# Attention, gated MLP and mixer on one core: all engine orders laid out anew

### Which function is being tuned?

```python
def reference(q, k, v, ...):
    # window attention, q, k, v: (4, 8, 576, 64)
    scores = scale * q @ k.T
    scores = where((rel >= 0) & (rel < 64), scores, -1e9)
    attn = exp(scores - max(scores)); attn = attn / (sum(attn) + 1e-09)
    x = heads_joined(attn @ v)                      # (4, 576, 512)
    # gated MLP
    h = maximum(x @ w_in, 0)                        # 1024 wide
    u, v = h[..., :512], h[..., 512:]
    v_n = (v - mean(v)) / sqrt(var(v) + 1e-06)
    v_s = einsum('ts,bsd->btd', w_spatial, v_n) + b_spatial[None, :, None]
    x = (u * v_s) @ w_out
    # mixer
    h = maximum(x.T @ w_tok1, 0) @ w_tok2           # over tokens, 576 -> 256 -> 576
    u = x + h.T
    return u + maximum(u @ w_ch1, 0) @ w_ch2        # 512 -> 1536 -> 512
```

### Which lines change?

Only the lists change: the order of the steps on each engine, and the order of the loads. No step is added or taken away, and the functions that carry them out are the same. The banks of PSUM follow from TensorE's list.

```diff
     PROLOGUE_PE = (
-        "Q0 K0 S0 S1 Q1 K1 S2 Q2 K2 T0 S3 T1 V0 S4 V1 T2 S5 T3 v0 + V2 V3 T4 T5 V4 V5 v1 Q3 K3 + Z4 S6 S7 v2 S8 + "
-        "u00 + u10 + T6 u20 T7 + V6 V7 u30 T8 + V8 v3 + w0 v4 + w1 u01 + w2 w3 u11 + w4 w5 u21 + u31 +").split()
+        "Q0 K0 Q1 S0 K1 S1 K2 S2 Q2 S3 T0 S4 T1 V0 V1 S5 T2 T3 V2 V3 T4 v0 T5 V4 V5 Q3 + K3 v1 Z4 S6 S7 + v2 + "
+        "u00 w0 + S8 T6 u10 + u20 T7 V6 + w1 V7 T8 w2 u30 V8 + v3 w3 w4 + v4 + u01 + u11 w5 + u21 + u31 +").split()
     FIRST_PE = (
-        "g00 + g10 + g20 + g30 + g01 + g11 S0 + g21 S1 + g31 S2 + y00 + T0 S3 y10 + T1 S4 y20 + y30 + y01 V0 V1 "
-        "T2 S5 T3 V2 + y11 V3 + t0 y21 T4 + t1 T5 y31 + a0 V4 t2 a1 V5 t3 S6 a2 t4 S7 a3 S8 a4 T6 b00 b10 b20 b30 "
-        "V6 b01 b11 T7 b21 b31 v0 V7 + T8 v1 V8 + v2 + v3 + v4 + u00 + u10 + u20 + u30 + u01 + u11 + u21 + u31 +").split()
+        "g00 + S0 S1 g10 + g20 + g30 + g01 + g11 + g21 + S2 T0 S3 g31 + y00 + y10 + S4 V0 y20 + y30 + S5 T1 T2 "
+        "y01 + y11 + t0 V1 y21 + y31 V2 T3 t1 + a0 a1 t2 t3 S6 T4 V3 S7 V4 t4 T5 a2 a3 a4 S8 V5 T6 v0 + b00 b10 "
+        "V6 T7 b20 b30 b01 b11 v1 T8 V7 + b21 V8 v2 + b31 v3 + v4 + u00 + u10 + u20 + u30 + u01 + u11 + u21 + u31 "
+        "+").split()
     LOOP_PE = (
-        "g00 S0 + S1 g10 + S2 g20 + g30 + g01 T0 S3 + T1 g11 + S4 g21 + V0 g31 + V1 y00 + T2 y10 + V2 y20 + T3 "
-        "y30 + y01 V3 + y11 T4 + t0 y21 V4 + t1 S5 y31 + a0 S6 S7 t2 a1 t3 T5 S8 a2 t4 a3 V5 T6 a4 T7 V6 V7 T8 "
-        "b00 b10 b20 b30 b01 b11 b21 b31 v0 + v1 V8 + v2 + v3 + v4 + u00 + u10 + u20 + u30 + u01 + u11 + u21 + "
-        "u31 +").split()
+        "g00 + S0 S1 g10 + g20 + g30 + g01 + S2 T0 g11 + S3 T1 g21 + g31 + y00 + y10 + y20 S4 V0 T2 S5 V1 V2 + "
+        "y30 + y01 S6 T3 t0 t1 T4 S7 + y11 + y21 + y31 + V3 V4 t2 t3 T5 S8 t4 V5 T6 a0 a1 a2 a3 v0 a4 + V6 T7 b00 "
+        "b10 b20 T8 b30 b01 v1 V7 V8 + b11 b21 v2 + v3 + b31 v4 + u00 + u10 + u20 + u30 + u01 + u11 + u21 + u31 +").split()
     EPILOGUE_PE = (
-        "g00 + g10 + g20 + g30 + g01 + g11 + g21 + g31 + y00 + y10 + y20 + y30 + y01 + y11 + t0 y21 + t1 y31 + a0 "
-        "t2 a1 t3 a2 t4 a3 a4 H0 b00 b10 b20 b30 b01 b11 b21 b31 H1").split()
+        "g00 + g10 + g20 + g30 + g01 + g11 + g21 + g31 + y00 + y10 + y20 + y30 + y01 + t0 t1 y11 + y21 + y31 + a0 "
+        "t2 t3 a1 t4 a2 a3 a4 H0 H1 b00 b10 b20 b30 b01 b11 b21 b31").split()
     PROLOGUE_ACT = (
-        "qe0 e0 qe1 e1 qe2 e2 e3 o0 o1 e4 xh0 e5 vr0 o2 o3 xh1 o4 o5 xh2 qe3 vh0 vr1 ze4 e6 e7 vr2 e8 uu00 vh1 "
-        "uu10 uu20 o6 vh2 o7 xh3 uu30 o8 xh4 vr3 wh0 vr4 wh1 vh3 uu01 wh2 wh3 vh4 uu11 wh4 wh5 uu21 uu31").split()
+        "qe0 qe1 e0 e1 qe2 e2 e3 o0 e4 o1 xh0 e5 o2 o3 xh1 o4 o5 qe3 xh2 vr0 ze4 vr1 e6 vh0 e7 vr2 e8 wh0 uu00 o6 "
+        "uu10 wh1 o7 xh3 wh2 uu20 vh1 uu30 o8 xh4 wh3 vh2 vr3 wh4 vr4 uu01 wh5 vh3 uu11 vh4 uu21 uu31").split()
     FIRST_ACT = (
-        "gh00 gh10 gh20 gh30 gh01 e0 gh11 e1 yy00 e2 e3 yy10 yy20 e4 yy30 gh21 o0 gh31 o1 e5 yy01 o2 o3 yy11 th0 "
-        "yy21 th1 yy31 o4 th2 o5 th3 e6 th4 e7 ah0 ah1 e8 o6 o7 vr0 o8 vr1 vh0 vr2 vh1 vr3 vh2 vr4 uu00 vh3 uu10 "
+        "gh00 gh10 e0 gh20 gh30 e1 gh01 yy00 gh11 e2 gh21 yy10 o0 e3 yy20 gh31 yy30 e4 yy01 e5 o1 yy11 yy21 th0 "
+        "th1 o2 yy31 th2 o3 th3 e6 th4 o4 ah0 ah1 e7 o5 vr0 e8 o6 o7 vr1 o8 vh0 vh1 vr2 vh2 vr3 vr4 uu00 uu10 vh3 "
         "uu20 vh4 uu30 uu01 uu11 uu21 uu31").split()
     LOOP_ACT = (
-        "e0 gh00 e1 gh10 e2 gh20 gh30 e3 gh01 gh11 e4 o0 o1 gh21 gh31 yy00 yy10 o2 yy20 yy30 o3 yy01 yy11 th0 o4 "
-        "yy21 th1 e5 yy31 e6 th2 th3 e7 e8 th4 o5 ah0 ah1 o6 o7 vr0 o8 vr1 vh0 vr2 vh1 vr3 vh2 vr4 uu00 vh3 uu10 "
-        "uu20 vh4 uu30 uu01 uu11 uu21 uu31").split()
+        "e0 gh00 e1 gh10 gh20 gh30 gh01 e2 gh11 yy00 yy10 e3 gh21 o0 o1 e4 o2 gh31 yy20 yy30 th0 th1 yy01 e5 e6 "
+        "yy11 yy21 yy31 o3 o4 th2 th3 e7 o5 e8 th4 ah0 ah1 o6 vr0 o7 o8 vh0 vr1 vr2 vh1 vr3 vh2 vr4 vh3 uu00 uu10 "
+        "uu20 uu30 vh4 uu01 uu11 uu21 uu31").split()
     EPILOGUE_ACT = (
-        "gh00 wb0 gh10 wb1 gh20 wb2 gh30 wb3 gh01 gh11 gh21 gh31 yy00 wb4 yy10 wb5 yy20 wb6 yy30 wb7 yy01 yy11 "
-        "th0 yy21 th1 yy31 uf0 th2 wb8 th3 wb9 th4 ah0 ah1 H0 wb10 wb11 H1 wb12 wb13").split()
+        "gh00 wb0 gh10 gh20 wb1 gh30 gh01 gh11 wb2 wb3 yy00 gh21 gh31 yy10 wb4 yy20 yy30 wb5 yy01 wb6 th0 wb7 th1 "
+        "yy11 yy21 yy31 uf0 th2 th3 th4 wb8 ah0 wb9 ah1 wb10 H0 H1 wb11 wb12 wb13").split()
     PROLOGUE_DVE = (
-        "ke0 m0 m1 ke1 vo1 r0 m2 r1 ke2 vo2 c0 m3 r2 c1 m4 r3 hv0 hv1 hv2 hv3 m5 lv0 xl0 lv2 r4 r5 c2 c3 hu0 hu1 "
-        "hu2 hu3 vs0 vo3 c4 c5 xl1 vn0 xl2 ke3 vl0 vs1 m6 m7 vo4 vn1 m8 r6 r7 vs2 r8 vl1 c6 c7 vn2 vl2 c8 xl3 xl4 "
-        "vs3 wl0 vn3 vs4 wl1 vl3 vn4 wl2 wl3 vl4 kt0 wl4 wl5 kt1").split()
+        "ke0 m0 ke1 m1 r0 ke2 m2 vo1 r1 c0 m3 r2 hv0 hv1 m4 c1 lv0 r3 hv2 r4 m5 c2 c3 xl0 r5 vo2 c4 hv3 c5 lv2 "
+        "xl1 vo3 hu0 hu1 ke3 hu2 vs0 xl2 m6 vn0 hu3 m7 r6 vs1 vl0 r7 m8 c6 vs2 r8 c7 wl0 vo4 vn1 c8 xl3 vn2 wl1 "
+        "wl2 kt0 xl4 vl1 wl3 vl2 vs3 wl4 vs4 kt1 vn3 vn4 wl5 vl3 vl4").split()
     FIRST_DVE = (
-        "sa00 sm00 sa10 gl00 ho0 sm10 ho1 sa20 gl10 ho2 sm20 ho3 sa30 gl20 ha0 sm30 ha1 qt0 sa01 gl30 ha2 sm01 "
-        "qt1 gl01 sa11 m0 sm11 qt2 m1 sa21 gl11 r0 qt3 sa31 m2 r1 qt4 m3 r2 qt5 vo1 m4 r3 qt6 qt7 r4 qt8 c0 c1 "
-        "sm21 sm31 gl21 gl31 hb0 hb1 c2 m5 c3 r5 tl0 c4 vo2 c5 tl1 vo3 tl2 m6 tl3 vo4 m7 tl4 r6 m8 r7 al0 al1 c6 "
-        "r8 te00 te10 te20 te30 te01 te11 c7 kt0 te21 te31 kt1 c8 vs0 vn0 vs1 vl0 vn1 vs2 vl1 vn2 vs3 vl2 vn3 vs4 "
-        "vl3 vn4 vl4").split()
+        "qt0 ho0 qt1 sa00 m0 sm00 ho1 qt2 sa10 sm10 ho2 gl00 gl10 sa20 sm20 r0 sa30 gl20 sa01 m1 qt3 sm30 qt4 "
+        "gl30 sm01 sa11 ho3 sm11 c0 gl01 sa21 r1 m2 m3 sm21 gl11 ha0 sa31 r2 qt5 sm31 gl21 gl31 r3 c1 ha1 m4 m5 "
+        "qt6 qt7 vo1 c2 r4 ha2 qt8 tl0 c3 tl1 vo2 r5 hb0 hb1 tl2 c4 m6 tl3 m7 c5 tl4 r6 al0 al1 c6 m8 r7 vo3 vs0 "
+        "r8 te00 te10 te20 te30 te01 c7 vn0 vo4 c8 te11 vs1 vn1 te21 vl0 vs2 vl1 vn2 te31 vl2 vs3 vn3 vs4 vl3 kt0 "
+        "vn4 vl4 kt1").split()
     LOOP_DVE = (
-        "qt0 qt1 qt2 qt3 vo1 qt4 sa00 m0 sm00 m1 sa10 qt5 gl00 sm10 r0 m2 sa20 gl10 sm20 sa30 r1 sm30 r2 gl20 qt6 "
-        "gl30 sa01 m3 sm01 qt7 sa11 c0 sm11 gl01 m4 sa21 gl11 c1 r3 qt8 sa31 r4 sm21 sm31 gl21 gl31 c2 c3 vo2 c4 "
-        "tl0 vo3 tl1 m5 r5 m6 m7 r6 tl2 tl3 m8 c5 r7 r8 tl4 c6 c7 al0 al1 c8 te00 kt0 te10 te20 te30 te01 vo4 "
-        "te11 te21 kt1 te31 vs0 vn0 vs1 vl0 vn1 vs2 vl1 vn2 vs3 vl2 vn3 vs4 vl3 vn4 vl4").split()
+        "qt0 vo1 qt1 qt2 m0 sa00 m1 sm00 sa10 qt3 qt4 r0 r1 gl00 sa20 qt5 sm10 gl10 sm20 sa30 sm30 gl20 sa01 gl30 "
+        "sm01 m2 gl01 sa11 c0 sm11 r2 m3 sa21 sm21 gl11 c1 c2 m4 sa31 r3 sm31 qt6 r4 m5 qt7 qt8 gl21 gl31 c3 m6 "
+        "m7 tl0 vo2 c4 tl1 r5 r6 c5 tl2 vo3 r7 m8 c6 tl3 tl4 vo4 r8 al0 al1 c7 te00 c8 te10 te20 vs0 te30 te01 "
+        "vn0 te11 vs1 vl0 vn1 te21 vs2 vl1 te31 vn2 vs3 vl2 vn3 vs4 kt0 vl3 vn4 kt1 vl4").split()
     EPILOGUE_DVE = (
-        "sa00 sm00 gl00 sa10 sm10 sa20 gl10 sm20 sa30 gl20 sm30 sa01 gl30 sm01 sa11 gl01 sm11 sa21 gl11 sm21 sa31 "
-        "gl21 sm31 gl31 tl0 tl1 tl2 tl3 tl4 al0 al1 H0 te00 te10 te20 te30 te01 te11 te21 te31 H1").split()
+        "sa00 sm00 gl00 sa10 sm10 gl10 sa20 sm20 sa30 gl20 sm30 gl30 sa01 sm01 gl01 sa11 sa21 sm11 gl11 sm21 sa31 "
+        "sm31 gl21 gl31 tl0 tl1 tl2 tl3 tl4 al0 al1 te00 te10 H0 te20 te30 H1 te01 te11 te21 te31").split()
     PROLOGUE_POOL = (
-        "n0 n1 n2 n3 lv1 lv3 n4 n5 lu0 lu1 lu2 lu3 rs0 rs1 n6 n7 n8 rs2 rs3 rs4").split()
+        "n0 n1 lv1 n2 n3 n4 n5 lv3 lu0 lu1 rs0 lu2 lu3 n6 n7 n8 rs1 rs2 rs3 rs4").split()
     FIRST_POOL = (
-        "lo0 lo1 lo2 lo3 n0 n1 n2 la0 la1 la2 n3 n4 lb0 lb1 n5 xh0 xh1 xl0 xl1 xh2 xl2 n6 n7 n8 xh3 xl3 rs0 xh4 "
-        "xl4 rs1 rs2 rs3 rs4").split()
+        "lo0 n0 lo1 lo2 lo3 n1 la0 n2 la1 n3 la2 n4 lb0 n5 xh0 xl0 lb1 n6 n7 xh1 xl1 n8 xh2 rs0 xl2 xh3 xl3 xh4 "
+        "rs1 xl4 rs2 rs3 rs4").split()
     LOOP_POOL = (
-        "n0 n1 n2 n3 n4 xh0 xh1 xl0 n5 xl1 n6 n7 n8 xh2 xl2 xh3 xl3 rs0 xh4 xl4 rs1 rs2 rs3 rs4").split()
+        "n0 n1 n2 n3 n4 n5 n6 xh0 xl0 n7 xh1 xh2 n8 xl1 xl2 rs0 xh3 xl3 xh4 xl4 rs1 rs2 rs3 rs4").split()
     EPILOGUE_POOL = (
         "wb0 wb1 wb2 wb3 wb4 wb5 wb6 wb7 uf0 wb8 wb9 wb10 wb11 wb12 wb13").split()
     ALL_SP = (
-        "lq00 lk00 lv00 lq01 lk01 lv01 lq02 lk02 lv02 lw00 lw01 lq03 lk03 lv03 lz04 lw02 lv04 lw06 lw03 lw04 lq10 "
-        "lk10 lv10 lv11 lw05 lq20 lv12 lv13 lv14 lk20 st00 st01 st02 st03 lv20 lv21 lq30 lv22 lv23 lk30 lv24 st10 "
-        "st11 st12 st13 lv30 lv31 lv32 lv33 lv34 st20 st21 st22 st23 wb40 wb41 wb42 wb43 wb44 wb45 wb46 uf40 wb47 "
-        "wb48 wb49 wb410 wb411 wb412 wb413 st30 st31 st32 st33").split()
+        "lq00 lk00 lq01 lv00 lk01 lk02 lq02 lv01 lw00 lv02 lw01 lz04 lk03 lv03 lq03 lv04 lw02 lq10 lk10 lw04 lv10 "
```

(3 more changed lines are left out.)

### What did one profiled run look like?

How to read it: one execution, slowest core, us unless ns; L and a number is a source line. 1 busy time by engine, 2 the same in 40 slices (tenths; PEclk the granted TensorE clock), 3 DMA queues, 4 the chain that set the end, 5 groups by cost and what they waited for, 6 DMA issues and landing times.

```text
span 712.1 us, 11482 instructions
## 1 busy us (share of the span) xinstructions
PE 686.2 (96%) x4205; PEld 632.7 (89%) x4205; DVE 308.9 (43%) x859; ACT 241.9 (34%) x660; POOL 153.1 (22%) x237
## 2 busy tenths in 40 slices
PE   5799988999999999999999999999999999999998
PEld 5588888889998899999999999998999998999996
DVE  4965896665946668465472321121121121121110
ACT  5555345523546235462337311221211221211211
POOL 3732325521226212252146700000000000000000
PEclk9989999999999999999999999999999999999999
DMA  8857014250052400103423200200200200200101
GB/s 166 237 141 123 1 35 83 52 134 1 1 97 44 128 2 1 31 4 120 153 92 109 92 20 1 89 0 1 88 0 0 88 0 0 90 1 0 45 1 44
DMA packets 99073, 41.21 MB, mean 58 GB/s; under 512 B 85968, under 2 KB 89616, under 8 KB 99024
## 3 DMA queue, kind: packets, MB, share of 16 engines
q1 hardware_dynamic: 99024, 40.56, 22.0%
HBM read 31.11 MB, written 9.44 MB: 57 GB/s over the span
## 4 chain that ended last, share of the span: by engine, by line
PE 88%; DVE 5%; issue 2%; ACT 2%; SPq 1%; POOL 1%; DMA 0%; DVEq 0%; POOLq 0%; ACTq 0%
PE ps L1086 66%; PE ps L1182 10%; PE ps L1126 4%; PE ps L1151 4%; PE ps L1136 2%; SPq L478 1%; PE ps L1327 1%; PE ps L1245 1%; DVE att L888 1%; DVE arena L923 1%; ACT att L699 1%; DVE att L908 1%; PE ps L1105 1%; DVE att L871 0%; DVE den L897 0%
## 5 line engine op out<-in xcount | busy, mean ns | idle before, releaser
L1086 PE MATMUL ps<-arena 128*128 128x288 f32 (+3 forms) x2064 | 360.2, 326 | 2.4 <-DVE arena L912 1.7
L1086 PEld LDWEIGHTS ps<-arena 128*128 128x128 f32 (+1 forms) x2064 | 324.4, 187 | 20.7 <-issue 3.0
L1086 PE MATMUL ps<-arena,att_r 128*128 128x512 f32 x648 | 161.1, 393 | 0.0
L1019 DVE SCALAR_TENSOR_TENSOR att_r<-ps,att_r 128x384 fp32r<-128x384 f32 x72 | 40.1, 558 | 250.3 <-ACT att_r L785 250.3
L1086 PEld LDWEIGHTS ps<-arena,att_r 128*128 128x128 f32 x648 | 120.6, 188 | 22.0
L785 ACT ACTIVATE att_r<-ps 128x384 fp32r<-128x384 f32 x72 | 35.4, 492 | 252.1 <-PE ps L1086 252.1
L1182 PE MATMUL ps<-arena 128*128 128x288 f32 (+1 forms) x560 | 95.6, 321 | 0.1
L1182 PEld LDWEIGHTS ps<-arena 128*128 128x128 f32 x560 | 80.6, 190 | 4.1 <-DVE arena L999 1.0
L617 POOL TENSOR_SCALAR att<-att,rinv 128x128 f32<-128x128 f32 x144 | 56.1, 408 | 94.8 <-DVE rinv L899 94.6
L699 ACT ACTIVATE att<-att,nmax 128x128 f32<-128x128 f32 x144 | 56.0, 391 | 37.7 <-DVE nmax L888 37.7
L1151 PE MATMUL ps<-att 128*128 128x128 f32 x288 | 39.6, 285 | 6.3 <-DVE att L908 5.8
(11 more groups left out here) (78 smaller groups left out, 479.1 us busy)
## 6 DMA issues: line engine op xcount, KB each, us to landing
u_scratch<-uy SPq DMA_DIRECT2D x16, 288.0 KB, 3.0
out_dram<-att SPq DMA_DIRECT2D x18, 256.0 KB, 2.1
att<-in_v_dram SPq DMA_DIRECT2D x16, 256.0 KB, 3.8
att<-in_q_dram SPq DMA_DIRECT2D x48, 72.0 KB, 2.6
att<-in_k_dram SPq DMA_DIRECT2D x48, 72.0 KB, 2.6
att<-in_moe_w_ch_dram SPq DMA_DIRECT2D x8, 384.0 KB, 5.6
att<-in_moe_w_ch_dram SPq DMA_DIRECT2D x6, 512.0 KB, 3.7
xT<-u_scratch SPq DMA_DIRECT2D x3, 768.0 KB, 4.8
```

What stands on the lines that cost most here:

```text
L1019: dve.scalar_tensor_tensor(out=h3[:, j % RING, 1, :], in0=ps[:, 6 + j % 2, 0:CK], scalar=0.0, in1=h3[:, j % RING, 0, :].bitcast(F32), op0= ...
L1086: ins = pe.matmul(dst, w[a], x[c], start=first and n == 0, stop=last and n == 2, skip_group_check=True)
```

### What were the times without the change?

| | |
|---|---|
| median of 3 runs | 713.12 us (712.9 to 713.96) |
| profiled execution, its time | 713.94 us |
| its span | 712.1 us |
| TensorE busy | 686.2 us, 96% |
| VectorE, ScalarE, GpSimd busy | 43%, 34%, 22% |
| mean granted TensorE clock | 0.993 |

### What did the forecast say?

TensorE, busy 686.2 of 712.1 us, sets the end; only its idle time and slow clock can be won. Waits and clock sum to at most 13.5 us, of which 6 us were counted on: 707.0 us, range 701.5 to 714.5 us.

### Faster or slower?

Faster: a run takes 2.7% less time than it did.

The changed kernel takes 693.41 us (median, 693.11 to 696.26) against 713.52 us before (712.9 to 713.96): 20.1 us less, ratio 0.9728 with a 95% interval of 0.9701 to 0.9755.

What follows compares the result with a forecast made beforehand.

Steps and rivals of the forecast that it cites:

- That the gain lies there and hardly in the later passes: Prologue and first pass hold what can be won; the later passes idle for 1.9 us and offer almost nothing.
- The sum of waits as a ceiling of 13.5 us: Prologue and first pass: 3.0 + 1.7 + 2.4 + 3.6 + 2.8 us, at most 13.5 us to win.
- four waits of TensorE: Prologue: 3.0 us before V4, 1.7 us before v0; first pass: 3.6 us before S0, 2.8 us before V0 and V1.
- 2.4 us of slow clock: Prologue, behind the 3.0 us wait: clock 0.50 for 4.8 us, half of which comes back if the wait goes.
- The discount to "somewhat under half": VectorE keeps all its work, so part of the waits returns elsewhere; 6 us of at most 13.5 us counted on.
- The slow case: Prologue: VectorE stands at key turn kt0 until about 68 us, v4 some 4 us late; 717 us; chance of slower 0.16.

### Why was the prediction wrong in size?

**The main cause of the 20.1 us** is that TensorE, which sets the end, no longer stands in the first pass, stands 4.0 us less in the prologue, and slows down in neither. The prologue went from 76.8 to 67.7 us and the first pass from 99.4 to 89.1 us in the traces, 19.4 of 20.7 us of span. On the chip the new first-pass lists with two value loads moved took 11.1 us off by themselves (702.01 against 713.12 us), and the new prologue lists with the new loads of that stretch took off 7.1 us (706.00 against 713.12 us).

**That the gain lies there and hardly in the later passes: right.** The later passes gave 2.4 us, the close 0.3 us.

**The sum of waits as a ceiling of 13.5 us: the first wrong step.** It added four waits of TensorE, 11.1 us, and 2.4 us of slow clock behind one of them. (Of its 2.8 us in front of V0 and V1 0.5 us stood in front of V2.) The 11.1 us were near what idle time gave back in these two stages, 11.3 us. Mis-sized was what TensorE's busy time would give: 2.4 us forecast, 8.1 us measured in the two stages and 9.4 us in the whole kernel. 5.0 us of it are the clock (0.7% of 712.1 us). The forecast took 4.8 us of the slow stretch in the prologue, which lasted 6.8 us (36.4 to 43.2 us), and left out the second one, 3.4 us from 91 us on. The rest, 4.4 us in the whole kernel, no run divides. The trace had more to win than 13.5 us in the two stages: 21.5 us of idle time less the 4.9 us start-up, and 5.0 us of clock, together 21.6 us; 19.4 us were won there.

**The discount to "somewhat under half": the wrong step that cost most,** 7.5 us (13.5 less 6), where the ceiling was 6.6 us too low (20.1 less 13.5). It argued that VectorE keeps all its work, so part of the waits comes back. For single moves this is true: with only the first q turn moved to the front, the 3.6 us wait of one score block became a 2.6 us wait of the next and the kernel gained nothing that can be measured (712.24 against 713.78 us); with two copies and a split moved ahead of a window copy it gained 3.4 us. In the new prologue it is true in part: 2.6 us of waiting for VectorE's copies came back in front of earlier blocks. For the whole new first pass it is false: TensorE's idle time there went from 7.3 us to nothing. VectorE was busy 72.15 of 99.39 us in the old first pass: 29.5 of the 32 us from 80 to 112 us, where TensorE's long waits lay, and 41.1 of the 64.2 us behind them. The new lists put most of the weight casts, which nobody needs yet, behind the first turned q blocks. The steps stayed the same, but not their time: VectorE's busy time in the prologue and the first pass fell from 124.6 to 116.5 us. How much of the gain is this, and how much the order, no run separates.

**The slow case, VectorE standing in the key turn: right as a mechanism, but averted, and priced too low.** With all new engine lists and the old order of the loads VectorE stood 11.8 us there and 9.1 us in a window copy, and the kernel took 722.91 us, 9.8 us more than before the change. In the changed kernel the k loads start at 45.5 instead of 56.0 us, and VectorE waits 1.25 us there. The new lists of the engines do not do that by themselves: with the old order of the loads they start at 56.08 us, because three weight loads ahead of the q and k loads were issued only from 42.38 us on. The changed kernel has these three behind them. The order of the loads is thus half of the mechanism: the same engine lists are 2.7% faster with it and 1.4% slower without it. The prediction treated it as a condition and gave it no term.

**The clock: right in kind, half in size.** The prediction counted 2.4 us for it; the mean clock of 0.993 shows 5.0 us. The slow level does not appear in the profiled execution of the changed kernel, whose waits behind the start-up are at most 1.4 us; of the other three one, 696.26 us long, had a mean clock of 0.998. The Trainium skill, "TensorE: Matmul & The Clock Gate", Part 1: The HAM clock gate, says that a recently idle array is gated to 1.2 GHz and a busy one released to 2.4 GHz. With that rule the traces agree in part: clock 0.50 for 6.8 us at the 3.0 us wait, and 1.00 throughout once the long waits were gone; but the 2.3 us wait of the old first pass, at 110 us, was followed by 1.00.

**What the change lost.** The last channel weights now wait in SyncE's queue behind stores, which are held by the last residuals: a new 1.2 us wait at the start of the channel layer.

### What carries over to other kernels?

- Before you discount a sum of waits, take the budget from the page of the profile: idle time of the engine that sets the end, plus (1 - mean clock) times the span. Then look whether the engine that it waits for is full over the whole stage or only around the wait. Here it was nearly full for 32 of the 99 us of the first pass, and the new layout of the whole stage left no wait in it.
- A single step moved in a tuned order mostly moves the wait to the next step (0 and 3.4 us here), while the lists of a stage laid out together, with two loads, left TensorE no idle time in it (11.1 us). Judge such a change by stage.
- Lists of engines and the list of loads are one schedule. A group of 16 loads that takes 9.8 us to issue is a long step of the queue; what stands behind it comes that much later, and an engine that now reaches its use earlier stands.

### What did the runs show of the hardware?

- The clock's fall is not tied to the longest wait, nor to the lists alone. In the kernel before it stayed at 1.00 at the 1.7 us wait and fell at 36.4 us, at the 3.0 us wait, for 6.8 us. With the same prologue, and one q turn moved in the first pass, it fell at 28.4 us, behind that 1.7 us wait, for 3.3 us. With two copies moved ahead it fell at 26.6 us, in the course of the 1.7 us wait, for the stretch below. So a trace of one execution prices the clock of that execution only.

```profile
26.60:33.40 6.80, 5.96 (x16) 4.83 (x17) 5.59 (x12) 0.57 (x3) 5.75 (x11) 0.50 0.77 228
```

- Some of VectorE's steps took 2.6 to 3.3 times as long beside GpSimd's splits. The work is the same in both kernels, yet the four 128x512 splits of x went from 1198 to 685 ns in the mean. In the kernel before, the split in front of v0 took 1.75 us while GpSimd ran two splits of its own; the rows are of VectorE and then GpSimd:

```profile
25.68 1.75 DVE L912 TENSOR_TENSOR arena<-xT,arena 128x512 fp32r<-128x512 f32 x1
...
25.13 3.44 POOL L641 TENSOR_TENSOR arena<-early,arena 128x512 fp32r<-128x512 f32 x2
```

In the changed kernel the same split runs at 30.91 us, with no GpSimd instruction from 30.3 to 33.0 us, and takes 0.68 us:

```profile
30.91 0.68 DVE L912 TENSOR_TENSOR arena<-xT,arena 128x512 fp32r<-128x512 f32 x1
...
28.99 1.27 POOL L641 TENSOR_TENSOR arena<-early,arena 128x512 fp32r<-128x512 f32 x1 [0.82 <-DVE arena L923]
33.02 2.65 POOL L641 TENSOR_TENSOR arena<-early,arena 128x512 fp32r<-128x512 f32 x2 [2.76 <-DVE arena L923]
```

The window copy in front of the copies that V4 waited for shows the same. In the kernel before its two halves took 1.22 and 1.39 us while GpSimd ran four splits:

```profile
33.55 1.22 DVE L855 COPY att<-att 64x512 f32<-64x512 f32 x1
34.78 1.39 DVE L857 COPY att<-att 64x512 f32<-64x512 f32 x1
...
33.22 5.30 POOL L641 TENSOR_TENSOR arena<-early,arena 128x512 fp32r<-128x512 f32 x4
```

In the changed kernel, with GpSimd idle, they took 0.42 us each:

```profile
31.62 0.42 DVE L855 COPY att<-att 64x512 f32<-64x512 f32 x1
```

The 1.7 us wait of v0 was for the slow split, and the 3.0 us wait of V4 for copies behind the slow window copy. By these durations, an estimate, up to 1.1 us of the first and 1.8 us of the second come from the two engines running beside each other, and the new order keeps them apart there. The Trainium skill, "GPSIMD Engine Reference", section 1 Specifications, says that GpSimd shares its SBUF interfaces with VectorE and contends with VectorE instructions that have two SBUF inputs, which these splits have; the durations of the splits agree, but no run isolated it.
